# One tile of early routing in a fused scan and two-layer expert kernel: token table, first gathers and the clearing of the intermediate array moved into the attention block

## The chip, the cores and the metric

The kernel runs on one core of a Trainium2 chip. The metric is the device time of one execution in microseconds (us). The median of three runs of the kernel before is 961.78 us (958.2 to 963.59).

## The reference, cut to what matters

```python
def _attn_ref(q, k, v, a_re, a_im):            # q, k, v, a_re, a_im: (4, 8, 768, 48)
    mag = np.sqrt(a_re * a_re + a_im * a_im)
    scale = np.minimum(mag, 0.999) / (mag + 1e-06)
    a_re_n, a_im_n = (a_re * scale, a_im * scale)
    for t in range(S):                          # complex decay of a 48x48 state per head
        new_re = ar * S_re - ai * S_im
        new_im = ar * S_im + ai * S_re
        S_re, S_im = (new_re + k_t (x) v_t, new_im)
        y[:, :, t] = q_t . S_re

def _moe_ref(x, w_gate, w1, w2):               # x: (3072, 384), 8 experts, F = 1024
    logits = x @ w_gate
    expert_idx = np.argmax(logits, axis=1)
    gate_w = softmax(logits)[expert_idx]
    for e in range(E):
        mask = expert_idx == e
        out[mask] = gate_w[mask, None] * (np.maximum(x[mask] @ w1[e], 0.0) @ w2[e])

x = attn_out.transpose(0, 2, 1, 3).reshape(3072, 384)
x = _moe_ref(x, ...)                            # layer one
out = _moe2_ref(x, ...)                         # layer two: the same with logits + modality_bias[modality_id]
```

All of it is float32. Each token goes to one expert in each layer, and the layers run one behind the other.

## The kernel before, in words

The program has two blocks. In each, the five engines run instruction streams of their own that wait for one another through semaphores, and no engine enters the second block before all have left the first.

**The attention block** (`attention_stage`) goes through N = 12 tiles of 256 tokens; three tiles make a batch (G = 3), so the state is carried over two of three borders. A tile consists of two halves c of 128 rows. The decays, phases and scaled q and k ("hats") of a tile are made two to four tiles ahead, in pairs (`pair_a`, `pair_b`), on ACT, POOL and DVE. In tile m TensorE runs `add_states` (L750), the second `turn_back` of the tile before (L842), four blocks of scores (L768), each followed by a turn of the next tile's hats (L778), then two `answer`s (L821), and the first `turn_back`. DVE masks the scores (L619), updates the states and copies the answer (`copy_x`, L651) into `x_sb`, along with the logits of layer one; SP stores it into the intermediate array `x_dram[0]` (L244).

**Routing of layer one** is made in two steps, the first for the tokens of the first 8 tiles (16 columns of 128 tokens, `SOON`). Its steps are methods of `Route`: `choose` (best expert by token), `count_chosen` (TensorE counts by expert, L1000), `gates` and `spread` (place of each token, L1061 to L1114), `hots` (one-hot matrices, L1122 to L1135), `fill` (32 matmuls, L1012), `lists` (the token table, L1215 to L1225) and `order` (the expert of each slot, L1151 to L1207). In tile 9 (N - 3) DVE clears the shared arena and chooses; in tile 10 TensorE counts behind its answers and DVE runs `gates` and `spread` behind `copy_x`; in tile 11 DVE builds `hots`; `fill`, `order` and `lists` come last. ACT loads the weights of the first two experts at the ends of tiles 9 and 10 (L532, L536).

**The expert block** (`expert_layers`) runs up to 31 slots of 128 tokens in each layer. For a slot POOL gathers 128 rows by the table (L1458, three slots ahead, four buffers), TensorE turns them (L1672) and ACT copies them to `x_t` (L1510); 48 matmuls of `w1` follow (L1684), a ReLU, and 16 of `w2` (L1693); DVE scales the result (L1563), in layer one it also makes the second layer's logits (L1569), and POOL scatters the rows into the next array (L1473). Rows that no slot writes must be zero in `x_dram[1]`: POOL clears `blank`, SP writes it over the whole array (L1420), and POOL waits for that write (L1498) behind its first three gathers. The first eight slots (`WHOLE`) are full slots from the first routing step. In front of the first slot SP also loads `wg`, the second layer's gate weights in every partition (L1413), and the bias (L1416).

The order at the border of the blocks is written out by hand:

```python
                route.order(dve, table, 0)                        # DVE, end of the attention block
                copy_x(N - 1, 1)
                route.lists(dve, 1, table, 0, cells, ready)
...
                for j in range(AHEAD):                            # POOL, start of the expert block
                    gather(0, j, j)
                nc.gpsimd.memset(blank[:], 0.0).then_inc(blank_made, 1)
                route.prepare(pool, nc.gpsimd)
                pool.wait_ge(blanked, 16)
```

## Time and profile before

| | |
|---|---|
| Median of the runs | 961.78 us (958.2 to 963.59) |
| The profiled execution: its time, its span | 963.36 us, 961.7 us |
| TensorE busy | 865.3 us, 90% of the span |
| TensorE weight loads | 716.2 us, 74% |
| VectorE (DVE) | 449.0 us, 47% |
| ScalarE (ACT) | 295.3 us, 31% |
| GpSimd (POOL) | 299.3 us, 31% |
| Mean granted TensorE clock | 0.962 |
| Attention block | up to 324 us |
| First product of layer one | at 334.06 us |

The span runs from the first to the last instruction of the profiled execution, and all points in time below are counted from its start. "Releaser" is the instruction or transfer that ended an engine's idle time. Names that end in "q" (SPq, ACTq, POOLq) are an engine's sequencer; its DMA issues stand under them. The granted clock is a share of 2.4 GHz.

### The profile page before, as it was taken

The numbers are of one execution on the slowest core, as the hardware profiler recorded it, in microseconds if no ns is written. First come the engines' busy times: TensorE is split into PE (matmuls) and PEld (weight loads), VectorE is DVE, ScalarE is ACT, GpSimd is POOL, SyncE is SP. The second block draws the span as 40 slices with busy tenths as digits, with TensorE's granted clock in tenths as the row PEclk, the third lists the DMA queues.
The fourth block names the chain that finished last, engine by engine and source line by source line (L and its number), as shares of the span: only waits on it lengthen the run. The fifth ranks groups of instructions, "written<-read, shape, count | busy, mean of one in ns | idle before, by whom it ended". The sixth has DMA issues, their size and how long they took to land.

```text
span 961.7 us, 17453 instructions
## 1 busy us (share of the span) xinstructions
PE 865.3 (90%) x6130; PEld 716.2 (74%) x6131; DVE 449.0 (47%) x1133; ACT 295.3 (31%) x472; POOL 299.3 (31%) x334
## 2 busy tenths in 40 slices
PE   0469998989798599999999999998999999999994
PEld 0248887878697488878778887786888887788773
DVE  7677596876665539644334444864181000000000
ACT  6956776968342011111111111111110111111110
POOL 6563547455300221332222332142102222222221
PEclk9877999999899799999999999998999999999998
DMA  9243636632239484455644555535101141114320
GB/s 285 43 121 86 148 85 156 151 80 59 42 69 311 165 297 155 176 204 187 252 164 158 184 199 203 185 121 214 40 18 44 42 173 33 33 33 172 112 91 22
DMA packets 136235, 127.73 MB, mean 133 GB/s; under 512 B 95148, under 2 KB 122836, under 8 KB 136016
## 3 DMA queue, kind: packets, MB, share of 16 engines
q1 hardware_dynamic: 122928, 99.12, 33.0%
q0 software_dynamic: 7232, 21.05, 6.5%
q10 hardware_dynamic: 5984, 6.32, 2.0%
q8 instruction: 61, 1.00, 0.4%
q14 instruction: 30, 0.25, 0.1%
HBM read 107.59 MB, written 20.05 MB: 133 GB/s over the span
## 4 chain that ended last, share of the span: by engine, by line
PE 61%; DMA 3%; issue 1%; POOL 0%; SPq 0%; DVE 0%; POOLq 0%
PE e_ps_h L1684 30%; PE e_ps_y L1693 28%; DMA all_ring<-in_moe_w_dram 2%; PE e_ps_x L1672 2%; PE e_ps_t L1012 2%; DMA e_x<-x_dram,e_of 1%; POOL out_dram L1473 0%; SPq L1248 0%; DVE e_y L1563 0%; PE e_ps_r L1001 0%; PE e_ps_r L1000 0%; POOL e_of L1454 0%; POOLq L1374 0%; SPq L1410 0%; POOLq L1471 0%
## 5 line engine op out<-in xcount | busy, mean ns | idle before, releaser
L1684 PE MATMUL e_ps_h<-e_x_t,all_ring 128*128 128x128 f32 x2592 | 302.7, 277 | 1.7 <-DMA all_ring<-in_moe_w_dram 1.1
L1684 PEld LDWEIGHTS e_ps_h<-e_x_t,all_ring 128*128 128x128 f32 x2592 | 297.5, 194 | 3.2 <-issue 3.2
L1693 PE MATMUL e_ps_y<-all_ring,e_h 128*128 128x384 f32 x864 | 287.6, 486 | 0.0
L1693 PEld LDWEIGHTS e_ps_y<-all_ring,e_h 128*128 128x128 f32 x864 | 160.0, 190 | 100.2
L1521 ACT ACTIVATE e_h<-e_ps_h 128x512 f32<-128x512 f32 x108 | 64.5, 597 | 238.9 <-PE e_ps_h L1684 238.9
L1510 ACT COPY e_x_t<-e_ps_x 128x384 f32<-128x384 f32 x56 | 26.8, 478 | 298.0 <-PE e_ps_x L1672 298.0
L1569 DVE SCALAR_TENSOR_TENSOR e_terms<-e_y,e_wg 128x384 f32<-128x384 f32 x232 | 113.5, 553 | 1.3
L1473 POOL DMA_INDIRECT x_dram<-e_y,e_to x29 | 34.0, 1172 | 200.1 <-DVE e_y L1563 197.3
L1563 DVE TENSOR_SCALAR e_y<-e_ps_y,all_t1b_gate 128x384 f32<-128x384 f32 x17 | 10.5, 618 | 173.9 <-PE e_ps_y L1693 173.9
L1473 POOL DMA_INDIRECT out_dram<-e_y,e_to x25 | 25.5, 1019 | 193.2 <-DVE e_y L1563 191.5
L1458 POOL DMA_INDIRECT e_x<-x_dram,e_of x59 | 63.1, 1070 | 48.4 <-POOL e_of L1454 48.4
L1563 DVE TENSOR_SCALAR e_y<-e_ps_y,all_t0b_gate 128x384 f32<-128x384 f32 x21 | 13.0, 617 | 111.3 <-PE e_ps_y L1693 109.4
L774 PE MATMUL at_ps_s<-at_q_t,at_k_t 96*128 96x128 f32 x384 | 52.5, 281 | 7.9 <-DVE at_scores L619 5.8
L774 PEld LDWEIGHTS at_ps_s<-at_q_t,at_k_t 96*128 96x128 f32 x384 | 47.6, 195 | 10.0 <-issue 8.9
L796 PE MATMUL at_ps_s<-all_arena,at_suffix 128*128 128x384 f32 x24 | 13.1, 636 | 37.0 <-POOL all_arena L303 36.9
L1672 PEld LDWEIGHTS e_ps_x<-all_ident,e_x 128*128 128x128 f32 x168 | 22.1, 146 | 30.0 <-issue 14.3
L1672 PE MATMUL e_ps_x<-all_ident,e_x 128*128 128x128 f32 x168 | 29.1, 284 | 14.0 <-DMA e_x<-x_dram,e_of 9.4
L833 PE MATMUL at_ps_y<-at_scores,at_vs 128*64 128x128 f32 x384 | 37.5, 282 | 3.7 <-issue 3.7
L762 PE MATMUL at_ps_u<-at_vb,at_k_hat 128*96 128x96 f32 x384 | 39.1, 266 | 1.7 <-issue 1.7
L461 ACT COPY at_k_t<-at_ps_t 96x512 f32<-96x512 f32 x48 | 27.8, 580 | 41.3 <-PE at_ps_t L787 41.3
L762 PEld LDWEIGHTS at_ps_u<-at_vb,at_k_hat 128*96 128x96 f32 x384 | 38.0, 182 | 1.8 <-issue 1.8
L289 POOL TENSOR_TENSOR all_arena<-all_arena,all_ring 128x768 f32<-128x768 f32 x12 | 24.0, 2018 | 44.5 <-ACT all_arena L405 44.5
(319 smaller groups left out, 1048.4 us busy)
## 6 DMA issues: line engine op xcount, KB each, us to landing
all_ring<-in_moe_w_dram SPq DMA_DIRECT2D x38, 1536.0 KB, 9.4
all_ring<-in_moe_w_dram ACTq DMA_DIRECT2D x4, 1536.0 KB, 11.3
all_ring<-in_a_re_dram SPq DMA_DIRECT2D x12, 384.0 KB, 3.7
all_ring<-in_a_im_dram SPq DMA_DIRECT2D x12, 384.0 KB, 4.6
all_ring<-in_q_dram SPq DMA_DIRECT2D x12, 384.0 KB, 4.8
all_ring<-in_k_dram SPq DMA_DIRECT2D x12, 384.0 KB, 5.2
at_vb<-in_v_dram SPq DMA_DIRECT2D x24, 192.0 KB, 3.5
at_vs<-in_v_dram SPq DMA_DIRECT2D x48, 96.0 KB, 3.2
```

What stands on the lines that cost most here:

```text
L461: nc.scalar.copy(to[:, n % 2, f // 2 * 2:f // 2 * 2 + 2].rearrange("p h t -> p (h t)"), ps_t[i % 2][0:R, :]).then_inc(t_free, 1)
L762: last = nc.tensor.matmul(ps_u[0:R, at:at + R], k_hat[:, r, h, j].rearrange("p z d -> p (z d)"), vb[:, n % 2, :, h, j * D:(j + 1) * D], st ...
L774: last = nc.tensor.matmul(ps_s[i % 2][:, h * P:(h + 1) * P], k_t[:, n % 2, half * HP + h, at], q_t[:, n % 2, half * HP + h, at], start=Tru ...
L833: last = nc.tensor.matmul(ps_y[h % 2 * HALF:(h % 2 + 1) * HALF, pair * P:(pair + 1) * P], vs[:, n % 2, c, h], scores[:, c, h], start=True, ...
L1458: pool.indirect_dma_start(x[L][:, j], None, x_dram[L], bass.IndirectOffsetOnAxis(ap=of[L][:, j:j + 1], axis=0), bounds_check=bound).then_i ...
L1473: pool.indirect_dma_start(x_dram[L + 1], bass.IndirectOffsetOnAxis(ap=to[L][:, j:j + 1], axis=0), y[L][:, j], None, bounds_check=bound, oo ...
L1510: nc.scalar.copy(x_t[:, j % 2].rearrange("p c t -> p (c t)"), ps_x[j % 2][:, 0:KC * P]).then_inc(t_copied, 1)
L1521: nc.scalar.activation(h[:, b * FB:(b + 1) * FB].rearrange("p c t -> p (c t)"), ps_h[b][:], ACT.Relu).then_inc(h_act, 1)
L1569: last = nc.vector.scalar_tensor_tensor(out=terms[:, k], in0=y[L][:, j], scalar=1.0, in1=wg[:, k], op0=ALU.mult, op1=ALU.mult, accum_out=e ...
L1672: last = nc.tensor.transpose(ps_x[j % 2][:, c * P:(c + 1) * P], x[L][:, j, c * P:(c + 1) * P], const["ident"][:])
L1684: last = nc.tensor.matmul(ps_h[f // FB][:, f % FB * P:(f % FB + 1) * P], w1_sb[:, b, c, f * P:(f + 1) * P], x_t[:, j % 2, c], start=(c == ...
L1693: last = nc.tensor.matmul(ps_y[j % 2][:, 0:DO], h[:, f], w2_sb[:, b, f], start=(f == 0), stop=(f == FC - 1))
```

## The change

The early routing runs a tile's length sooner. In tile 10 TensorE counts ahead of the answers, into free columns of `ps_u` instead of `ps_t`; a semaphore `taken` keeps tile 11's `add_states` from that tensor until `spread` has copied the counts out, for which `spread` gets one copy more. `gates` and `spread` run before `copy_x(10, 0)`, and `hots` at the end of tile 10. In tile 11 `fill` comes behind the scores and ahead of the answers, and DVE runs `lists` and `order` before the first `copy_x`. POOL issues the first three gathers of layer one at its end of the attention block, behind waits for the table, for the stores of the first eight tiles and for the cleared array. Their buffers (`x0`, `of0`) move into the arena. The intermediate array `x_dram[1]` is cleared by three DMAs on ACT's queue at the ends of tiles 6, 7 and 8, from a part of `vb` that is always zero. SP no longer waits for the last stores at the end of the block; POOL does that at its hook at slot 5.

```diff
--- before.py
+++ after.py
@@ -55,7 +55,7 @@
-                    ready, first_expert):
+                    ready, first_expert, x_sb, stored, early, x_next):
@@ -121,7 +121,6 @@
-        x_sb = t_.sb("x", [P, 2, HP, R])
@@ -142,7 +141,6 @@
         qk_loaded = [t_.sem(f"qk_loaded{r}") for r in range(RING)]
         v_loaded = [t_.sem(f"v_loaded{r}") for r in range(2)]
         gate_loaded = t_.sem("gate_loaded")
-        stored = [t_.sem(f"stored{r}") for r in range(2)]
         made = t_.sem("made")
         moved = t_.sem("moved")
         rest = t_.sem("rest")
@@ -191,12 +189,14 @@
         cleared = t_.sem("cleared")
         ids_loaded = t_.sem("ids_loaded")
         coded = t_.sem("coded")
-        counts_in, cells_in = (t_turn["hat", N - 1, 2 * HP - 2 + i] for i in range(2))
-        spare = [ps_t[counts_in % 2][:, 256 * i:256 * i + route.spans[0] * E] for i in range(2)]
+        blanked = t_.sem("blanked")
+        counted_in, cells_in = N - 2, t_turn["hat", N - 1, 2 * HP - 1]
+        spare = [ps_u[:, 512 * i + HP * R:512 * i + HP * R + route.spans[0] * E] for i in range(2)]
         cells = ps_t[cells_in % 2][:, 0:3 * 32]
 
         MADE = 16
         REST = 4
+        PARTS = 3
 
         def flat(ap):
             return ap.rearrange("p h j d -> p (h j d)")
@@ -274,8 +274,6 @@
                             load_a(n + RING)
                             load_qk(n + RING)
                 store(N - 1, 1)
-                for r in range(2):
-                    sp.wait_ge(stored[r], 32 * N)
 
             @block.gpsimd
             def _(pool):
@@ -384,6 +382,19 @@
                 nc.gpsimd.affine_select(out=const["before"][:], in_=const["before"][:], compare_op=ALU.is_gt,
                                         fill=0.0, base=0, pattern=[[1, P]], channel_multiplier=-1).then_inc(rest, 1)
                 pool.wait_ge(rest, REST + 1)
+                seen = route.spans[0] * P
+                bound = pool.to_reg(seen - 1)
+                pool.wait_ge(blanked, 16 * PARTS)
+                for r in range(2):
+                    pool.wait_ge(stored[r], seen // TILE * 32)
+                pool.wait_ge(ready, 1)
+                for j in range(SLOTS_DEEP - 1):
+                    nc.gpsimd.tensor_copy(early["of"][:, j:j + 1], table["of"][:, j:j + 1])\
+                        .then_inc(early["of_copied"], 1)
+                    pool.wait_ge(early["of_copied"], j + 1)
+                    pool.indirect_dma_start(early["x"][:, j], None, x_dram[0:seen],
+                                            bass.IndirectOffsetOnAxis(ap=early["of"][:, j:j + 1], axis=0),
+                                            bounds_check=bound).then_inc(early["gathered"][j], 16)
 
             @block.scalar
             def _(act):
@@ -523,6 +534,13 @@
                     each((decay_of,), a)
                     if b:
                         nc.scalar.preload_act_table_set("natural_log_exp_and_others")
+                    if N - 4 - PARTS < m <= N - 4:
+                        part = B * S // P // PARTS
+                        at = (m - N + 3 + PARTS) * part
+                        rows = x_next.rearrange("(p r j) d -> p r (j d)", p=HALF, j=2)[:, at:at + part]
+                        act.wait_ge(zeroed, 7)
+                        act.dma_start(rows, vb[0:HALF, 0, 1].rearrange("p h d -> p (h d)").unsqueeze(1)
+                                      .to_broadcast([HALF, part, H * 2 * D])).then_inc(blanked, 16)
                     if m == N - 3:
                         act.wait_ge(cleared, 1)
                         rows = modality.bitcast(I32).rearrange("(i p j z) -> j p i z", p=HALF, j=2, z=2)
@@ -724,11 +742,15 @@
                     each((make_decay,), a)
                     for half in range(2):
                         mask(m, 1, half)
+                    if m == counted_in:
+                        route.gates(dve, 1, 0, route.spans[0])
+                        route.spread(dve, 1, True, 0, *spare)
+                    if m == N - 1:
+                        route.lists(dve, 1, table, 0, cells, ready)
+                        route.order(dve, table, 0)
                     each((exponents,), a[:1])
                     each((round_off, keep_part, make_abs), b[1:])
                     each((make_hats,), b[:1])
-                    if m == N - 1:
-                        route.hots(dve, 1)
                     copy_x(m, 0)
                     each((exponents,), a[1:])
                     if m == N - 3:
@@ -736,12 +758,9 @@
                         route.prepare(dve, nc.vector)
                         route.choose(dve, 0, route.spans[0], None, False)
                     if m == N - 2:
-                        route.gates(dve, 1, 0, route.spans[0])
-                        route.spread(dve, 1, True, 0, *spare)
                         make_code()
-                route.order(dve, table, 0)
+                        route.hots(dve, 1)
                 copy_x(N - 1, 1)
-                route.lists(dve, 1, table, 0, cells, ready)
 
             @block.tensor
             def _(pe):
@@ -869,6 +888,8 @@
                 pe.wait_ge(gate_loaded, 32)
                 for m in range(N):
                     a, b = pair_a(m), pair_b(m)
+                    if m == counted_in + 1:
+                        pe.wait_ge(route.taken, 2)
                     add_states(m)
                     each(sum_phase, b)
                     if m >= 1:
@@ -877,20 +898,22 @@
                         for half in range(2):
                             score(m, c, half)
                             turns(m, 2 * c + half, 2 * c + half + 1)
+                    if m == counted_in:
+                        pe.wait_ge(mid_made, m + 1)
+                        pe.wait_ge(state_made, states_until(m))
+                        route.count_chosen(pe, 1, *spare)
+                    if m == N - 1:
+                        pe.wait_ge(t_free, cells_in + 1)
+                        route.fill(pe, 1, cells)
                     answer(m, 0)
                     turns(m, 4, 6)
                     each(sum_decay, a[:1])
                     answer(m, 1)
                     turns(m, 6, 8)
-                    if m == N - 2:
-                        pe.wait_ge(t_free, counts_in + 1)
-                        route.count_chosen(pe, 1, *spare)
                     turn_back(m, 0)
                     each(sum_decay, a[1:])
                     each(sum_steps, a if m else SECOND)
                 turn_back(N - 1, 1)
-                pe.wait_ge(t_free, cells_in + 1)
-                route.fill(pe, 1, cells)
 
 
 class Carve:
@@ -966,6 +989,7 @@
+        self.taken = sems.sem("taken")
@@ -1070,8 +1094,10 @@
         tiles, end = self.tiles[:, g], self.end[:, g]
         dve.wait_ge(self.chosen_ready, turn)
         dve.wait_ge(self.ranked, turn)
+        nc.vector.tensor_copy(rank, within.rearrange("p (t e) -> p t e", e=E)).then_inc(self.taken, 1)
         self.then(dve, nc.vector.tensor_copy(in_tile, over
                                              .rearrange("p (t e) -> p e t", e=E)))
+        dve.sem_inc(self.taken, 1)
         self.then(dve, nc.vector.tensor_tensor_scan(upto.rearrange("p e t -> p (e t)"),
                                                     self.going[g][:].rearrange("p e t -> p (e t)"),
                                                     in_tile.rearrange("p e t -> p (e t)"), 0.0,
@@ -1091,8 +1117,8 @@
         self.then(dve, nc.vector.scalar_tensor_tensor(
             out=upto, in0=self.start[:].unsqueeze(2).to_broadcast([P, E, T]), scalar=float(P),
             in1=upto, op0=ALU.mult, op1=ALU.add))
-        self.then(dve, nc.vector.tensor_tensor(rank, upto.rearrange("p e t -> p t e"),
-                                               within.rearrange("p (t e) -> p t e", e=E), ALU.add))
+        dve.wait_ge(self.taken, 2 * turn)
+        self.then(dve, nc.vector.tensor_tensor(rank, rank, upto.rearrange("p e t -> p t e"), ALU.add))
         if whole:
             self.then(dve, nc.vector.scalar_tensor_tensor(
                 out=self.numer[:, 0:T], in0=end.unsqueeze(1).to_broadcast([P, T, E]), scalar=float(P),
@@ -1263,7 +1289,7 @@
-def expert_layers(nc, x_dram, w1s, w2s, weights, tables, const, w_gate, bias, first, ready0):
+def expert_layers(nc, x_dram, w1s, w2s, weights, tables, const, w_gate, bias, first, ready0, stored, early):
@@ -1285,16 +1311,15 @@
     NEST = (28, 24)
     with ExitStack() as ctx:
         t_ = Tools(nc, ctx, "e_")
-        of = [t_.sb(f"of{L}", [P, DEEP], I32) for L in range(2)]
+        of = [early["of"], t_.sb("of1", [P, DEEP], I32)]
         to = [t_.sb(f"to{L}", [P, DEEP], I32) for L in range(2)]
-        x = [t_.sb(f"x{L}", [P, DEEP, DX]) for L in range(2)]
+        x = [early["x"], t_.sb("x1", [P, DEEP, DX])]
         y = [t_.sb(f"y{L}", [P, DEEP, DO]) for L in range(2)]
         x_t = t_.sb("x_t", [P, 2, KC, P])
         h = t_.sb("h", [P, FC, P])
         wg = t_.sb("wg", [P, E, DO])
         terms = t_.sb("terms", [P, E, DO])
         eight = t_.sb("eight", [P, E])
-        blank = t_.sb("blank", [P, 1, DX])
         logit = t_.sb("logit", [P, NSLOT, E])
         token = t_.sb("token", [P, NSLOT])
         is_m = t_.sb("is_m", [P, NSLOT])
@@ -1318,11 +1343,11 @@
-        of_copied = [t_.sem(f"of_copied{L}") for L in range(2)]
+        of_copied = [early["of_copied"], t_.sem("of_copied1")]
-        gathered = [[t_.sem(f"gathered{L}{j}") for j in range(DEEP)] for L in range(2)]
+        gathered = [early["gathered"], [t_.sem(f"gathered1{j}") for j in range(DEEP)]]
@@ -1333,8 +1358,6 @@
-        blank_made = t_.sem("blank_made")
-        blanked = t_.sem("blanked")
@@ -1416,9 +1439,6 @@
                 sp.dma_start(bias_sb[:].rearrange("p m e -> p (m e)"),
                              bias.rearrange("m e -> (m e)").unsqueeze(0).to_broadcast([P, NM * E]))\
                     .then_inc(bias_loaded, 16)
-                sp.wait_ge(blank_made, 1)
-                sp.dma_start(x_dram[1].rearrange("(p r) d -> p r d", p=P), blank[:].to_broadcast([P, N // P, DX]))\
-                    .then_inc(blanked, 16)
                 for k in range(2, E):
                     load_next(0, k, k, tables[0][0]["ends"][0:1, k - 2:k - 1])
                 sp.wait_ge(ready[0], 2)
@@ -1477,6 +1497,8 @@
                 def hook(L, n):
                     if (L, n) == (0, WHOLE - AHEAD):
                         pool.wait_ge(ready[0], 2)
+                        for r in range(2):
+                            pool.wait_ge(stored[r], N // TILE * 32)
                     if (L, n) == (0, 27):
                         pool.wait_ge(ready[1], 1)
                         for j in range(DEEP):
@@ -1491,11 +1513,7 @@
                             pool.wait_ge(scattered[0][j], issued)
                             pool.sem_inc(waited, 1)
 
-                for j in range(AHEAD):
-                    gather(0, j, j)
-                nc.gpsimd.memset(blank[:], 0.0).then_inc(blank_made, 1)
                 route.prepare(pool, nc.gpsimd)
-                pool.wait_ge(blanked, 16)
                 for L in range(2):
                     slots(pool, L, slot, None, None, hook)
 
@@ -1779,15 +1797,25 @@
         ready = t_.sem("ready")
         soon = make_table(carve, "t0a_", NSLOT, E)
 
+        x_sb = t_.sb("x_out", [P, 2, H // 2, 2 * D])
+        stored = [t_.sem(f"stored{r}") for r in range(2)]
+        early = {
+            "of": carve.sb("of0", [P, SLOTS_DEEP], I32),
+            "x": carve.sb("x0", [P, SLOTS_DEEP, DX]),
+            "of_copied": t_.sem("of_copied0"),
+            "gathered": [t_.sem(f"gathered0{j}") for j in range(SLOTS_DEEP)],
+        }
+        assert carve.at <= arena.shape[1]
+
         def first_expert(sp, e):
             load_expert(sp, weights, e, e, w1_1, w2_1)
 
         attention_stage(nc, q, k, v, a_re, a_im, w_gate_1, x_dram[0], const, ring, arena, first, ids, code, modality,
-                        soon, ready, first_expert)
+                        soon, ready, first_expert, x_sb, stored, early, x_dram[1])
         tables = ((soon, make_table(t_, "t0b_", NSLOT, E)),
                   (make_table(t_, "t1a_", NSLOT, E), make_table(t_, "t1b_", NSLOT, E)))
         expert_layers(nc, (x_dram[0], x_dram[1], out), (w1_1, w1_2), (w2_1, w2_2), weights, tables, const,
-                      w_gate_2, bias, first, ready)
+                      w_gate_2, bias, first, ready, stored, early)
 
 
 # ---- launch: one core; inputs and outputs as the reference has them ----
```

## Rows read from the trace of the kernel before

**Rows 1.** The page, chain that ended last: shares of the span by engine.

```profile
PE 61%; DMA 3%; issue 1%; POOL 0%; SPq 0%; DVE 0%; POOLq 0%
```

**Rows 2.** Chain in order of time: start us, us, what.

```profile
325.70 6.08 DMA e_x<-x_dram,e_of
...
331.82 0.90 PE e_ps_x L1672 x3
...
334.06 7.77 PE e_ps_h L1684 x48
...
346.99 0.33 PE e_ps_x L1672 x3
347.32 5.36 PE e_ps_h L1684 x48
...
662.92 4.40 issue
```

**Rows 3.** Timeline of TensorE: start us, us, what, [idle before <- releaser].

```profile
301.50 2.93 PE L762 MATMUL at_ps_u<-at_vb,at_k_hat 128*96 128x96 f32 x32 [1.68 <-issue]
...
309.16 2.02 PE L774 MATMUL at_ps_s<-at_q_t,at_k_t 96*128 96x128 f32 x16 [2.02 <-DVE at_scores L619]
...
317.71 1.11 PE L848 MATMUL at_ps_n<-at_spread,at_y_t 112*128 112x104 f32 x8 [0.84 <-DVE all_logit L657]
318.65 3.73 PE L1012 MATMUL at_ps_t<-all_arena 128*128 128x96 f32 x32
```

**Rows 4.** Timeline of DVE, tiles 10 and 11 and the new block.

```profile
299.86 0.56 DVE L656 COPY at_x<-at_ps_n 128x384 f32<-128x384 f32 x1 [7.03 <-PE at_ps_n L848]
...
307.30 0.55 DVE L636 TENSOR_TENSOR at_mid<-at_carry,at_ps_u 96x384 f32<-96x384 f32 x1
...
313.75 2.35 DVE L1135 TENSOR_TENSOR all_arena<-all_row,all_arena 128x1024 f32<-128x1024 f32 x2
...
322.42 0.26 DVE L1215 COPY all_arena<-at_ps_t 128x96 f32<-128x96 f32 x1 [2.02 <-PE at_ps_t L1012]
...
323.80 0.18 DVE L1225 TENSOR_SCALAR all_arena<-all_arena 128x31 int32<-128x31 int32 x1
331.98 0.27 DVE L1650 MEMSET e_logit<- 128x248 f32 x1 [8.01 <-DMA e_bias<-n_moe_modality_bias_dram]
```

**Rows 5.** Timeline of POOL, its first instruction of the expert block.

```profile
324.58 0.18 POOL L1454 COPY e_of<-all_arena 128x1 int32<-128x1 int32 x1 [75.21 <-POOLq L204]
```

**Rows 6.** DMA issues: what, queue, count, KB each, median us to landing.

```profile
x_dram<-e_blank SPq DMA_DIRECT2D x1, 4608.0 KB, 15.6
```

**Rows 7.** Timeline of ACT, tiles 7, 8 and 9.

```profile
231.90 0.59 ACT L468 COPY at_y_t<-at_ps_y 128x512 f32<-128x512 f32 x1 [1.34 <-PE at_ps_y L837]
...
242.21 1.58 ACT L446 ACTIVATE all_ring<-all_ring 128x768 f32<-128x768 f32 x2
...
288.36 0.31 ACT L993 ACTIVATE all_arena<-all_arena 128x128 f32<-128x128 f32 x1 [5.30 <-issue]
```

**Rows 8.** Line 575, 240 to 252 us: ns min/median/max, first and last start.

```profile
L575 DVE TENSOR_TENSOR all_arena<-all_ring x2: 544/3100/5655, 243.1 to 248.7; 128x384 f32<-128x384 f32 x2
```

**Rows 9.** Line 236, 289 to 300 us: the last load of v.

```profile
L236 SPq DMA_DIRECT2D at_vs<-in_v_dram x1: 952/952/952, 288.5 to 288.5; - x1
...
DMA to landing us min/median/max: 12.9/12.9/12.9
```

**Rows 10.** Timeline of SP, the last two stores.

```profile
320.33 1.09 SPq L244 DMA_DIRECT2D x_dram<-at_x  x2
```

**Rows 11.** Windows: us, busy by engine, granted clock, DMA share, GB/s.

```profile
300.00:310.00 10.00, 6.48 (x63) 6.35 (x64) 8.72 (x33) 0.00 (x0) 0.00 (x0) 1.00 0.94 344
```

**Rows 12.** Windows of TensorE alone: us, busy, granted clock, DMA share, GB/s.

```profile
663.00:667.30 4.30, 0.00 (x0) 0.88 0.62 205
...
322.40:325.00 2.60, 0.00 (x0) 0.99 0.05 12
325.00:328.00 3.00, 0.00 (x0) 0.50 0.87 248
```

## Prediction

> **What bounds the kernel now.** I read the page first: its chain by engine [rows 1] is nearly all TensorE, DVE, POOL and SP have 0%, and the largest DMA shares are expert weights and one gather. So time can only be won where TensorE stands still or runs at a low clock. Then the chain in order of time [rows 2]: from 334.06 on the expert layers run back to back (48 products of `w1` in 5.36 us, then 16 of `w2`), except between 325.70 and 334.06, where a gather (6.08 us), two turns and a wait lead to the first products. Those take 7.77 us instead of 5.36. The stretch before it I read engine by engine in the timelines. In the last attention tile (m = 11, called N - 1 in the code) TensorE starts `add_states` at 301.50, loses 2.02 us to DVE's masks before the third block of scores, and ends with 32 `fill` matmuls, 3.73 us from 318.65 [rows 3]. DVE can only then run `lists` (322.42 to 323.98) [rows 4]; behind the end of the block POOL's first copy is at 324.58 [rows 5], its first gather at 325.70, and the rows land at 331.8, beside the 1.5 MB load of `wg`. The path is fill, lists, block end, gather, turn: TensorE does nothing for over nine microseconds, and its clock falls.
>
> **Blank of the middle array.** Removed: SP's one transfer of 4.6 MB, 15.6 us from issue to landing [rows 6], and POOL's wait for it. That wait holds back no matmul, since POOL's first three gathers stand ahead of it; gain 0. Added: three transfers of 1.5 MB on ACT's queue, at the ends of tiles 6, 7 and 8, each some 5.2 us if it goes at the old rate (15.6 / 3). Issuing costs ACT time. Nearest rows: four issues held ACT for 5.30 us at 288.36, 1.3 each [rows 7]; the bound below is about nothing, as an issue to a free queue can lie in an idle gap. I take 1.3, three times. Tile 6: ACT is full there, but a lag of 1.3 us is made up in the idle 1.34 us before 231.90 [rows 7]; what TensorE needs meanwhile, the copies of turned hats, is two turns ahead. Tile 7: the issue sits ahead of the two arctans (242.21, [rows 7]), which `add_turn` waits for and then all of TensorE. But the first `add_turn` takes 5.66 us where the second takes 0.54 [rows 8]: in that time POOL scales q and k, and DVE gets through only when POOL is done. Starting it 1.3 us later eats into 5.1 us that are lost anyway. Tile 8: nothing of ACT is due. Sum 0, and if that cover were gone 1.3 to 2.6 us. The transfers also compete with SP's loads of v. The row nearest is the last v load for tile 11, issued at 288.5, which landed 12.9 us later [rows 9] because 3 MB of weights went beside it, and half of those bytes give tile 10's v some 5 us more than it takes now; it has over 6 us of slack. 0, bound +1.
>
> **Routing in tile 10.** The counts move ahead of the answers (two small bf16 matmuls), and `gates` and `spread` (6.4 us, and one more copy of 0.3 us) move ahead of `copy_x(10, 0)`. DVE has a hole of 7.03 us exactly there (the row of 299.86, [rows 4]). After it stand `make_code` and `hots` (0.4 and 4.3 us, the latter ending with the 2.35 us at 313.75 of [rows 4]) where before stood 6.8 us. So DVE is ready for tile 11 at about 305.0 instead of 307.30. TensorE doesn't start tile 11 sooner: 301.50 is the landing of v (288.5 + 12.9, [rows 3, 9]), and that load isn't touched. But the idle 2.02 us before the third scores go, since DVE now keeps up: -2.0. The new wait for `taken` stands ahead of `add_states(11)` and is met some 6 us earlier; 0. If `spread` ran over the hole, `copy_x(10, 0)` and tile 11's DVE work would be queued behind it; there is 0.3 us of room, and what exceeds it costs nothing until DVE is later than the 305.4 at which tile 11 first needs it; price at most 1.
>
> **Fill, lists and order in tile 11.** `fill` moves from the end to behind the scores: it starts at about 311.1 - 2.0 = 309.1 and takes 3.73, to 312.8. Everything behind it on TensorE (answers, `turn_back`) is that much later. The last `turn_back`, 317.71 + 1.11 = 318.82 before, ends at 318.82 - 2.02 + 3.73 = 320.5 [rows 3]. DVE runs `lists` at 312.9 to 314.4 and `order` (2.2 us) to 316.6, in a hole that ends only when the first `turn_back` does (about 318.6); 0. What is late next is `copy_x(11, 1)` (0.56 us, to 321.2) and SP's two stores, whose issue takes 1.09 us behind the copy [rows 10]: 322.3. The wait of SP for the landing of all stores is gone, moved to POOL's hook at slot 5, long past. From the last instruction of a block to the first of the next is 0.60 us (323.98 to 324.58, [rows 4, 5]); that gives 322.9 for TensorE's first turn.
>
> **The gathers.** POOL has idled for 75 us before its first copy [rows 5]; its new waits (blank parts, stores of tiles 0 to 7) are met by then. `lists` ends at 314.4, the copy and the gap before the first gather take 1.1 us as now (324.58 to 325.70), so the three gathers are issued at 315.6, 317.8 and 320. Landing needs between 3 us and the 6.08 of [rows 2], which had `wg` beside it; I take 3.2, as nothing but two small stores moves. The first is there at 319 to 321.7, at either end before 322.9. So the gather leaves the path: turn at 322.9 instead of 331.82, **-8.9 us**.
>
> **Clock.** TensorE stood from 322.4. The granted clock was still 0.99 until 325.0 and 0.50 (1.2 instead of 2.4 GHz) behind it, into the first products; in the later idle stretch of 663 to 667.3 the mean was 0.88, so it fell there after some 3.3 us. Over the idle 2.02 us of tile 11 it stayed 1.00 [rows 11, 12]. The new gap is 320.5 to 322.9, 2.4 us, between these, nearest to the one that cost nothing. I take the clock as held. Then the 48 products cost 5.36 instead of 7.77, **-2.4**, and the way from first turn to first product, 2.24 us (0.90 of it the first turn, [rows 2]), becomes 1.2 with two turns of a little over the 0.33 that one adds at 346.99: **-1.0**. If it falls, both are lost.
>
> **First slots.** SP issues `wg` and bias 1.7 us sooner, and TensorE is 10 us sooner. DVE waited for the bias until 331.98 [rows 4]; now until about 330.3, and it is ready for the first y at some 337, while slot 0 ends at 324.1 + 10.5 = 334.6. With two PSUM buffers TensorE needs that y evicted only when slot 2 writes, at about 351; 0. ACT's exponent waits for DVE until about 335.4 and the next ReLU is due at 337.5: cover 2 us, price of what exceeds it. In the later `spread`s the extra copy (0.3 to 0.4 us) lies in DVE's own time; and the chain has no wait on DVE anywhere [rows 1]; 0.
>
> **Sum.** -8.9 - 2.4 - 1.0 = -12.3 us. Profiled: 961.7 - 12.3 = 949.4 span, and with the 1.7 us that lie around it (963.36 against 961.7) 951.1. The profiled run stands 1.6 us above the median of the runs shown, 961.78, so the forecast for the median is 961.78 - 12.3 = **949.5 us**.
>
> **Rivals.** (a) *The clock falls in the new gap.* For: 2.4 us is close to the 2.6 after which it was seen at 0.50. Against: the row with 2.02. Only 8.9 is gained: 952.9. (b) *TensorE's entry into the new block has a price that the gather's wait hid.* All that is seen of entering is POOL and SP, 0.6 us; TensorE was held till 331.8 whatever its own start cost. At the start of the next layer it stood for 4.40 us of "issue" [rows 2]. Taking that in place of 0.6 costs 3.8, and the clock goes with it (3.4): 956.7; half of it without the clock: 951.4. Against: that place follows nested branches, this one doesn't. A rule of the Trainium skill bears on it (Runtime: NRT & Kernel Launch, section Instruction fetch mechanics): instructions are fetched ahead in order, and a taken branch to a page that isn't held must wait for a fetch. By that rule the entry to the slot's code would stall here as at 662.92, and the time be the 956.7 of before; the trace agrees so far as that wait has no other releaser. (c) *The expert layers' own preparations become the bound:* less room for ACT's exponent behind the bias load. Each microsecond over the 2 us of cover costs one; bias landing at 7 us again gives no cost, 4 us later gives 951.5. (d) *Slower: ACT stands still until each blank transfer is taken up.* SP and ACT issues were held where queues were full (ACT's 5.30, [rows 7]). It would bite at tiles 6 and 7. If ACT were held for the transfer's length of 5.2 us, tile 6 would cost 3.9, tile 7 0.1 (5.1 is covered), tile 8 some 1.4, less than half of the gain: 954.9. It decides from about 9 us held per transfer: 7.7 + 3.9 + 5.2 = 16.8, giving 966.3. Against: the same bytes in one issue didn't hold SP. (e) *The change doesn't do what it says:* gathers land after 322.9, if `lists` is late or POOL slow. That must be over 4 us off; a gather landing at 326 gives 3 back and the clock: 956.
>
> **How the numbers follow.** Forecast 0.48; (a) 0.22; (b) 0.14; (c) 0.05; (d) 0.04 at its slow end and 0.02 at its mild one; (e) 0.05. The range: the forecast less the 2.7 us by which half of the spread of the runs shown can move a median, so 946.8, up to the end of (b), 956.8; outside are the slow end of (d) and some tails, 0.15. A measurement of this kernel tells 0.5%, 4.8 us, from no change. Below 957.0 lie the forecast, (a), nearly all of (b), (c) and (e): 0.90. Within: 0.06. Slower: 0.04.
>
> **What would show it.** Right: first turn at 322 to 323.5 with no DMA as its releaser; first gather issued near 315.6 and landed by 320; no idle before the third scores of tile 11; clock 1.00 through the gap and 5.4 us for the first 48 products; 12 us shift of every later slot. Wrong: an "issue" wait of several microseconds ahead of the first turn (b), a clock of 0.50 (a), idle TensorE at 218 to 256 beyond what is there now (d), `copy_x(10, 0)` later than 300. The whole forecast falls if attention itself gets longer ahead of 301.5.

## The result, and the profile after

The median of 11 runs is 955.52 us (951.97 to 959.08), that of the kernel before 961.34 us (956.25 to 963.59, 11 runs). The ratio of the two, after to before, is 0.9943, with a 95% interval of 0.9922 to 0.9964: faster by 5.8 us, or 0.6%, where 12.3 had been forecast. The profiled execution took 955.81 us with a span of 954.1, so 7.6 less than the 961.7 before. The same kernel again, against 34 runs of the one before:

> The changed kernel once more, as a common reference. Theory A (the trace's shift of 7.6 us is the change's whole worth, and what is missing to the forecast of 12.3 is TensorE's clock at two gaps, the block border and the wait for v in tile 11): ratio to the kernel before 0.992 to 0.994, and the first 48 products of layer one again take about 8.0 us, the gap before the first turn about 2.9 us. Rival B (the profiled pair was a lucky one and the change is worth under 4 us): ratio above 0.996.

It gave a median of 954.68 us (948.42 to 955.81, 11 runs), ratio 0.9921 (0.9895 to 0.9948), span 954.0. I take the gain to be 5 to 8 us, which is the size to explain; the two intervals together reach from 3.5 to 10 us. The profiled run of before stood 2.0 us above its median, which is why the two profiles differ by more than the medians do.

The chain of the changed kernel in order of time at the border of the blocks (start us, us, what), which answers to [rows 2]:

```profile
323.37 0.02 ACTq L1522
323.39 0.52 issue
323.91 0.69 PE e_ps_x L1690 x3
...
325.93 7.99 PE e_ps_h L1702 x48
...
339.07 0.33 PE e_ps_x L1690 x3
...
443.53 11.43 DMA all_ring<-in_moe_w_dram
...
655.35 4.60 issue
```

The gather is no longer in it. The first turn comes at 323.91 (before: 331.82), 7.91 us earlier; the first product at 325.93 (334.06), 8.13 earlier. But the products take 7.99 us, not 5.36, so that slot 2's turn is 7.92 us earlier (346.99 before). At the one load of expert weights in the chain the lead shrinks by 0.42: the load took 11.01 us before and takes 11.43. The 4.40 us at the start of layer two became 4.60. The span ends 7.6 ahead.

TensorE's timeline in the last tile and at the border, which answers to [rows 3]:

```profile
300.79 4.27 PE L781 MATMUL at_ps_u<-at_vb,at_k_hat 128*96 128x96 f32 x32 [2.65 <-DMA at_vs<-in_v_dram]
304.89 1.06 PE L867 MATMUL at_ps_n<-at_spread,at_y_t 112*128 112x104 f32 x8
305.79 3.98 PE L793 MATMUL at_ps_s<-at_q_t,at_k_t 96*128 96x128 f32 x32
309.60 3.71 PE L1036 MATMUL at_ps_t<-all_arena 128*128 128x96 f32 x32
...
319.90 1.11 PE L867 MATMUL at_ps_n<-at_spread,at_y_t 112*128 112x104 f32 x8 [0.90 <-DVE all_logit L675]
323.91 0.69 PE L1690 MATMUL e_ps_x<-all_ident,all_arena 128*128 128x128 f32 x3 [2.90 <-ACTq L1522]
```

The scores now run without a break (the idle 2.02 us is gone) and `fill` follows at once. But `add_states` takes 4.27 us for the same 32 matmuls that took 2.93, behind a wait for v of 2.65 instead of 1.68. TensorE came to this wait 1.68 us sooner than before (298.14 against 299.82), v only 0.71 sooner (300.79 against 301.50). Most of that lead isn't the change's: at the start of tile 10 this profile already stood 1.21 us ahead (281.90 against 283.11), in code that is nearly the same up to there.

DVE's timeline, which answers to [rows 4] (`lists`, which writes the new table, begins with line 1241; before, it began at 322.42):

```profile
298.30 0.56 DVE L674 COPY all_x_out<-at_ps_n 128x384 f32<-128x384 f32 x1
...
301.35 2.35 DVE L1161 TENSOR_TENSOR all_arena<-all_row,all_arena 128x1024 f32<-128x1024 f32 x2
...
313.35 0.26 DVE L1241 COPY all_arena<-at_ps_t 128x96 f32<-128x96 f32 x1 [2.86 <-PE at_ps_t L1036]
```

`spread` fits into the hole of 7.03 us and `copy_x(10, 0)` follows without idle time. `hots` ends at 303.7 (forecast 305.0), `lists` starts 0.45 later than forecast.

The windows of TensorE (start:end, us, busy, granted clock, DMA share, GB/s), which answer to [rows 11, 12]:

```profile
300.00:300.50 0.50, 0.00 (x0) 0.72 0.97 311
300.80:305.00 4.20, 4.20 (x33) 0.66 0.99 376
...
322.00:324.00 2.00, 0.09 (x1) 1.00 0.61 171
324.00:326.00 2.00, 1.54 (x7) 0.53 0.89 289
326.00:330.00 4.00, 4.00 (x19) 0.50 0.77 301
```

The clock fell twice where I had it held. In the wait for v it fell while TensorE stood (0.72 over the half microsecond from 300.00; the mean over `add_states` is 0.66). At the border it was still 1.00 up to 324.00, and fell only when TensorE was at work again, behind a gap of 2.90 us: 0.53 over the next 2 us, and 0.50 over more than half of the first products.

POOL's timeline at the border, which answers to [rows 5], and the instructions of POOL and SP at the end of the block (line 204, queried as a source: ns min/median/max, then first and last start). The DRAIN is the instruction with which each engine ends the block, and at the event semaphores behind it the engines meet:

```profile
315.91 1.23 POOL L395 DMA_INDIRECT all_arena<-x_dram,all_arena  x1 [0.63 <-POOL all_arena L392]
317.63 1.05 POOL L395 DMA_INDIRECT all_arena<-x_dram,all_arena  x1 [0.28 <-POOL all_arena L392]
319.15 1.04 POOL L395 DMA_INDIRECT all_arena<-x_dram,all_arena  x1 [0.27 <-POOL all_arena L392]
323.45 0.48 POOL L1005 MEMSET r_going<- 128x176 f32 x2 [3.26 <-POOLq L204]
```

```profile
L204 POOLq DRAIN  x1: 3917/3917/3917, 318.9 to 318.9; - x1
...
L204 SPq DRAIN  x1: 374/374/374, 322.8 to 322.8; - x1
L204 SPq EVENT_SEMAPHORE  x1: 17/17/17, 323.3 to 323.3; - x1
```

The gathers are issued at 315.9, 317.6 and 319.15 (forecast: 315.6, 317.8, 320) and no turn waits for one. But POOL now stands in a DRAIN at the end of the block until 322.8. SP's ends at 323.2, and the first semaphores of line 204 come right behind it.

### The profile page after: what moved, and what is told of

Its sections match the earlier page's. It is cut to its first block, busy times and chain, and to the rows that moved or that the text cites. A ratio compares the mean times of both kernels' runs of the same rounds, so it can differ in the third digit from the quotient of the medians.

```text
span 954.1 us, 17463 instructions
## 1 busy us (share of the span) xinstructions
PE 865.5 (91%) x6130; PEld 716.6 (75%) x6131; DVE 450.7 (47%) x1137; ACT 295.5 (31%) x472; POOL 299.4 (31%) x333
## 4 chain that ended last, share of the span: by engine, by line
PE 62%; DMA 2%; issue 1%; POOL 0%; SPq 0%; DVE 0%; POOLq 0%; ACTq 0%
PE e_ps_h L1702 30%; PE e_ps_y L1711 28%; DMA all_ring<-in_moe_w_dram 2%; PE e_ps_x L1690 2%; PE e_ps_t L1036 2%; POOL out_dram L1493 0%; SPq L1274 0%; DVE e_y L1581 0%; PE e_ps_r L1025 0%; PE e_ps_r L1024 0%; POOLq L1397 0%; SPq L1433 0%; POOLq L1491 0%; ACTq L1522 0%
## 5 line engine op out<-in xcount | busy, mean ns | idle before, releaser
L1702 PE MATMUL e_ps_h<-e_x_t,all_ring 128*128 128x128 f32 x2592 | 302.6, 277 | 2.4 <-DMA all_ring<-in_moe_w_dram 1.4
L1478 POOL DMA_INDIRECT e_x<-x_dram,e_of x28 | 30.1, 1074 | 23.4 <-POOL e_of L1474 23.4
L1478 POOL DMA_INDIRECT all_arena<-x_dram,all_arena x28 | 29.7, 1061 | 22.5 <-POOL all_arena L1474 22.5
L301 POOL TENSOR_TENSOR all_arena<-all_arena 128x768 f32<-128x768 f32 x12 | 31.5, 2640 | 14.7 <-DVE all_arena L569 14.7
```

Source lines behind the costliest of these rows:

```text
L301: nc.gpsimd.tensor_tensor(tot_l[:, n % 2], both[0], both[1], ALU.add).then_inc(tot_made, 1)
L1478: pool.indirect_dma_start(x[L][:, j], None, x_dram[L], bass.IndirectOffsetOnAxis(ap=of[L][:, j:j + 1], axis=0), bounds_check=bound).then_i ...
L1702: last = nc.tensor.matmul(ps_h[f // FB][:, f % FB * P:(f % FB + 1) * P], w1_sb[:, b, c, f * P:(f + 1) * P], x_t[:, j % 2, c], start=(c == ...
```

## The experiments

### The gathers without the rest, and the rest without the gathers

`gathers_in_block_two` is the changed kernel with its three early gathers put back at the start of POOL's stream in the expert block.

```diff
                 pool.wait_ge(ready, 1)                           # end of the attention block
-                for j in range(SLOTS_DEEP - 1):
-                    nc.gpsimd.tensor_copy(early["of"][:, j:j + 1], ...)
...
-                    pool.indirect_dma_start(early["x"][:, j], ...)
...
+                for j in range(AHEAD):                           # start of the expert block
+                    nc.gpsimd.tensor_copy(of[0][:, j:j + 1], ...)
...
+                    pool.indirect_dma_start(x[0][:, j], ...)
                 route.prepare(pool, nc.gpsimd)
```

> The changed kernel with the first three gathers put back to the start of the expert block; early table, early blank and everything else stay. The gather is then on the path again: copy and gap 1.3 us, 3.2 to 6.1 us to landing with the wg load beside it. Theory A (the early gathers carry the gain): first turn at about 323.4 + 1.1 + 6.1 = 330.6 instead of 323.9, so 5 to 7 us slower than the changed kernel, ratio to before about 0.999 to 1.000. Rival C (the gain comes from routing that ends sooner, the gather would be hidden by the block's own start): under 2 us slower than the changed kernel.

Median 959.8 us (12 runs), ratio 0.9991 (0.9965 to 1.0016). From its chain in order of time:

```profile
325.19 6.43 DMA all_arena<-x_dram,all_arena
...
331.66 0.90 PE e_ps_x L1690 x3
...
333.89 6.21 PE e_ps_h L1702 x32
```

The gather is on the path again, 6.43 us, and the first turn is at 331.66, as before (331.82). The medians show no gain (the interval leaves room for at most 0.35%, 3.4 us). So the routing moved up by a tile and the blank parts aren't seen to bring anything by themselves; they make early gathers possible.

Without early gathers POOL's DRAIN, too, is as short as it was in the kernel before, 51 ns in both:

```profile
L204 POOLq DRAIN  x1: 51/51/51, 316.1 to 316.1; - x1
```

`blank_alone` is the kernel before, with the middle array cleared by ACT's three transfers instead of SP's one.

```diff
+                    if N - 4 - PARTS < m <= N - 4:
+                        act.dma_start(rows, vb[0:HALF, 0, 1]...to_broadcast(...)).then_inc(blanked, 16)
...
-                sp.dma_start(x_dram[1]..., blank[:].to_broadcast([P, N // P, DX]))
...
-                pool.wait_ge(blanked, 16)
```

> The kernel before with one part of the change alone: the intermediate array is cleared by three DMAs on ACT's queue at the ends of tiles 6, 7 and 8, in place of SP's one in the expert block. Prediction's term: 0, since ACT's issue time lies in idle gaps and under POOL's scaling; ratio 0.999 to 1.001. Rival D (the issues or the traffic of 4.6 MB delay attention, which would explain what is missing): 1.5 to 4 us slower, ratio 1.002 to 1.004, with TensorE's add_states of tile 8 or 9 later in the trace.

Median 961.81 us (12 runs), ratio 1.0005 (0.9984 to 1.0026). In the changed kernel an issue holds ACT's queue for 0.58 to 0.70 us, half of the 1.3 taken, and a part lands after 9.6 us. The terms set at nothing (SP's write gone, ACT's issues, the traffic beside v) come to nothing together, with an interval from 1.5 us faster to 2.5 us slower; no run takes them one by one.

Its tile 11, in which TensorE's code is that of the kernel before, has a row that bears on the clock:

```profile
299.69 4.46 PE L772 MATMUL at_ps_u<-at_vb,at_k_hat 128*96 128x96 f32 x32 [1.45 <-issue]
```

Here a wait of 1.45 us, shorter than the 1.68 of the kernel before, was followed by matmuls as slow as in the changed kernel (4.46 against 4.27, where the kernel before had 2.93). So the kernel before can lose its clock at this place too, and its profile, with 2.93, may have been a lucky one.

### The clock at the border

`filler_at_border` adds three matmuls behind the last `turn_back`, whose result nobody reads (a filler, to shorten the gap).

```diff
                 turn_back(N - 1, 1)
+                for _ in range(3):
+                    nc.tensor.matmul(ps_u[:, 0:352], ident[:], spread[:].rearrange("p k w -> p (k w)")[:, 0:352],
+                                     start=True, stop=True)
```

> The changed kernel with three more matmuls of 128x352 behind the last turn_back of the attention block, whose results nobody reads: TensorE's idle 2.9 us before the first turn become about 1.2. Theory A: the granted clock stays 1.00 over the border, the first 48 products take 5.4 instead of 8.0 us, and the kernel is 3 to 3.5 us faster than the changed one, ratio to before about 0.990. Rival E (the clock falls anyway, since these gaps aren't what decides it, or the time comes back at a later wait): no difference to the changed kernel.

Median 953.66 us (12 runs), ratio 0.9923 (0.9898 to 0.9947), beside 0.9921 for the unchanged kernel in the same comparison. TensorE's timeline, and two stretches of its chain:

```profile
318.79 1.96 PE L918 MATMUL at_ps_u<-at_spread,all_ident 128*128 128x352 f32 x6
321.85 0.52 PE L1693 MATMUL e_ps_x<-all_ident,all_arena 128*128 128x128 f32 x3 [1.10 <-ACTq L1525]
...
323.70 5.60 PE L1705 MATMUL e_ps_h<-e_x_t,all_ring 128*128 128x128 f32 x48 [0.34 <-issue]
```

```profile
334.79 5.36 PE e_ps_h L1705 x48
...
659.43 1.73 issue
```

The filler did its work: the 48 products take 5.60 us instead of 8.00, the two turns 0.52 each instead of 0.68 and 0.87. Slot 2's products start at 334.79, in `again` at 339.55, so 4.76 us sooner; 2.20 of these were there at the last `turn_back` already (317.84 against 320.04), since this run's attention block ran ahead. The filler's own share is 2.56 us. But the span is only 2.2 us shorter in all. 1.73 us went in a stop of TensorE within the first products of layer two, where `again` stops for 0.41, and the weight load took 11.85 instead of 11.26. The local gain is plain in the profile, and the medians don't show it.

`two_fillers` adds to this the filler ahead of tile 11 that is described below.

> The changed kernel with filler matmuls at both of TensorE's gaps, the wait for tile 11's v and the border; nothing else moves. Theory A: add_states 2.9 us and the first 48 products 5.4 to 5.6 us, 4 us less than the changed kernel ahead of slot 1, ratio to before about 0.989. Rival E: both are seen in the trace, and the ratio stays at 0.992.

Median 955.62 us (12 runs), ratio 0.9945 (0.9916 to 0.9974). `add_states` took 2.93 us. At the border the gap behind the filler was 1.05 us and yet the products took 7.22. Windows of TensorE:

```profile
322.00:324.00 2.00, 1.04 (x6) 1.00 0.80 209
324.00:326.00 2.00, 1.74 (x8) 0.56 0.97 356
326.00:330.00 4.00, 4.00 (x31) 0.79 0.48 187
```

The turns still ran at full clock (0.52 us each), then it fell, with TensorE half busy in 322 to 324. The same filler stands in four runs. In two profiles the products took 5.60 us (`filler_at_border`, `later_and_filler`), in two they didn't (7.22 here, 7.16 in `all_three`); without a filler they took 6.68 us or more in all six profiles with early gathers. The Trainium skill (TensorE: Matmul & The Clock Gate, section Part 1: The HAM clock gate) says that the number of slow matmuls of one kernel varies from run to run, because the monitor's window isn't aligned with the kernel. The 5.60 and 7.22 us behind nearly equal gaps (1.10 and 1.05 us) fit that; no run here shows the reason.

### The wait for v in tile 11

`filler_at_v_wait` puts three such matmuls ahead of the `taken` wait of tile 11; it has a single time.

```diff
                     if m == counted_in + 1:
+                        pe.wait_ge(t_free, t_turn["hat", N - 1, 2 * HP - 1] + 1)
+                        for _ in range(3):
+                            nc.tensor.matmul(ps_t[0][:, 0:352], ident[:],
+                                             spread[:].rearrange("p k w -> p (k w)")[:, 0:352], ...)
                         pe.wait_ge(route.taken, 2)
```

> The changed kernel with three matmuls of 128x352 in TensorE's wait for tile 11's v, whose results nobody reads; nothing else moves. If the clock is lost through that gap, add_states of tile 11 takes 2.9 us instead of 4.1 to 4.3 and everything up to the border comes 1.3 us sooner. If the clock falls for another reason (the heavy DMA traffic of the weights), it still takes over 4 us.

953.96 us, span 952.3. TensorE's timeline:

```profile
299.72 2.93 PE L781 MATMUL at_ps_u<-at_vb,at_k_hat 128*96 128x96 f32 x32 [0.61 <-DMA at_vs<-in_v_dram]
...
307.20 3.71 PE L1041 MATMUL at_ps_t<-all_arena 128*128 128x96 f32 x32
```

From the start of `add_states` to that of `fill` it is 7.48 us, in the changed kernel 8.81 (300.79 to 309.60): 1.33 us, all of them in `add_states`. The clock was 1.00 over it (299.70 to 302.70), with the DMA engines as busy as in the changed kernel (share 1.01 against 0.99). So the slow `add_states` was the clock, and the traffic alone doesn't lower it. `two_fillers` repeats the 2.93.

`weights_later` takes the wait itself away: ACT issues the first expert's weights, which share the DMA engines with v, later in tile 10.

```diff
                     copy_hats(m, 4, 6)
+                    if m == N - 2:
+                        act.wait_ge(hats, 40)
+                        first_expert(act, 0)
...
-                        first_expert(act, 0)                     # was at the end of tile 9
```

> The changed kernel with the weights of expert 0 loaded one tile later (ACT issues them behind the fifth and sixth copies of tile 10's turns instead of at the end of tile 9), so that tile 11's v isn't behind 3 MB of weights. Theory A says that TensorE's 2.65 us wait for v and the low clock behind it (32 matmuls in 4.1 instead of 2.8 us) cost time: the wait goes, add_states starts at about 298.2 and takes 2.9 us, but DVE, busy with hots until 303.7, is late next, so the border comes only 2 us sooner; ratio to before about 0.990. Rival F (the weights, moved, hold up the gathers or the first slot, landing at 317): no gain or a loss against the changed kernel.

Median 952.82 us (6 runs), ratio 0.9913 (0.9884 to 0.9943). TensorE's timeline and windows:

```profile
296.87 2.88 PE L782 MATMUL at_ps_u<-at_vb,at_k_hat 128*96 128x96 f32 x32
...
304.36 2.12 PE L794 MATMUL at_ps_s<-at_q_t,at_k_t 96*128 96x128 f32 x16 [1.90 <-DVE at_scores L638]
306.28 5.28 PE L1037 MATMUL at_ps_t<-all_arena 128*128 128x96 f32 x32
```

```profile
304.30:306.30 2.00, 1.94 (x17) 0.96 1.03 424
306.30:309.00 2.70, 2.70 (x15) 0.50 1.02 396
```

The wait for v is gone and tile 11 starts 3.9 us sooner, but `hots` on DVE ends only 1.1 us sooner (302.6 against 303.7), so the wait for DVE's masks is back with 1.90 us, and behind it the clock fell: `fill` took 5.28 us instead of 3.71. This row speaks against the row on which I had built. There an idle 2.02 us cost nothing, here a shorter one is followed by 0.50, and it came after TensorE had worked for almost 2 us at full clock again (0.96 over the first window). The ratio is the lowest of all, but its interval overlaps that of `again`.

`later_and_filler` is `weights_later` and the border filler.

> weights_later (weights of expert 0 one tile later) with the three filler matmuls at the border. Both gave a little each. If gains ahead of the layers arrive at the end, the first 48 products take 5.4 to 5.6 us and the ratio to before is 0.987 to 0.989, the best so far; rival E (given back at weight loads and in the first slot of layer two): 0.991 or more.

Median 953.51 us (12 runs, 946.06 to 958.24), ratio 0.994 (0.9909 to 0.9972) in a comparison in which the kernel before had 959.34. Its profile was the shortest of all, span 947.3, with products of 5.60 us; 3.4 us of that were attention that happened to be ahead (`add_states` of tile 10 at 278.49, in the changed kernel 281.90). Its ratio is no better than the changed kernel's. But its tile 11 has something to say; TensorE's timeline:

```profile
302.06 2.02 PE L794 MATMUL at_ps_s<-at_q_t,at_k_t 96*128 96x128 f32 x16 [1.89 <-DVE at_scores L638]
303.91 3.71 PE L1040 MATMUL at_ps_t<-all_arena 128*128 128x96 f32 x32
```

The same gap at the same place of the same code as in `weights_later`, 1.89 against 1.90 us, and here `fill` stayed fast (3.71 against 5.28). A gap of this length may cost the clock or not.

### The end of the block

`later_and_answer_first` is `weights_later` with `hots` moved behind the masks of tile 11 and the first answer ahead of `fill`, so that nothing on TensorE waits for DVE's one-hot matrices early.

```diff
-                        route.hots(dve, 1)                       # DVE, end of tile 10
...
                     if m == N - 1:
+                        route.hots(dve, 1)
                         route.lists(dve, 1, table, 0, cells, ready)
...
+                    answer(m, 0)                                 # TensorE
                     if m == N - 1:
                         route.fill(pe, 1, cells)
-                    answer(m, 0)
```

> As weights_later, and hots moved from the end of tile 10 to behind the masks of tile 11, with the first answer ahead of fill. DVE is then free when tile 11 starts at 298.2, and the answer lies beside hots. Theory A (each microsecond taken out of the tiles before the border arrives at the border, as nothing else is late there): scores end at about 304, fill 308.5 to 312, border 4 us sooner than in the changed kernel, ratio to before 0.987 to 0.989. Rival: lists comes at 312 to 313.6 as before, so the third gather lands at about 322 and the first slots wait; no better than weights_later.

Median 956.14 us (10 runs), ratio 0.9941 (0.9917 to 0.9965). TensorE started `add_states` at 298.19, 2.6 us sooner than in the changed kernel, and the first turn is 2 us later. Its timeline, and line 204:

```profile
309.72 5.41 PE L1037 MATMUL at_ps_t<-all_arena 128*128 128x96 f32 x32 [2.03 <-DVE all_arena L1162]
...
319.86 1.11 PE L868 MATMUL at_ps_n<-at_spread,at_y_t 112*128 112x104 f32 x8 [1.75 <-DVE all_logit L676]
325.88 0.87 PE L1691 MATMUL e_ps_x<-all_ident,all_arena 128*128 128x128 f32 x3 [4.92 <-ACTq L1523]
```

```profile
L204 POOLq DRAIN  x1: 4419/4419/4419, 320.7 to 320.7; - x1
...
L204 SPq DRAIN  x1: 374/374/374, 322.7 to 322.7; - x1
```

Again a wait of 2.03 us for DVE and a clock that fell behind it (5.41 for `fill`); `two_early_gathers` and `all_three` repeat it (2.02 and 2.03 us, 5.41 both). And at the end of the block SP was done at 323.1, but POOL's DRAIN lasted until 325.1; all engines' semaphores come at 325.2 and 325.3. The last gather had been issued at 320.96, late because `lists` was.

`two_early_gathers` is this kernel with the third gather put at POOL's start of the expert block, behind a wait for the stores; it has a single time.

```diff
-                for j in range(SLOTS_DEEP - 1):
+                for j in range(SLOTS_DEEP - 2):
...
+                gather(0, AHEAD - 1, AHEAD - 1)                  # start of the expert block
                 route.prepare(pool, nc.gpsimd)
```

> later_and_answer_first with only two of the three early gathers in the attention block and the third at POOL's start of the expert block. In later_and_answer_first the block's end waits for POOL's drain (320.7 + 4.4 = 325.1 us) while SP's is done at 323.1. If that drain follows from the early gathers, the border moves with the last of them: POOL's drain ends 1.5 us sooner against the end of the attention work, so that the time from the last turn_back's end (321.0) to the first turn (325.9) goes from 4.9 to 3.4 us. If the drain has another cause, it stays at 4.9.

956.91 us, span 955.2. Line 204 and TensorE's timeline:

```profile
L204 POOLq DRAIN  x1: 4210/4210/4210, 320.4 to 320.4; - x1
...
L204 SPq DRAIN  x1: 379/379/379, 323.9 to 323.9; - x1
```

```profile
325.39 1.86 PE L1694 MATMUL e_ps_x<-all_ident,all_arena 128*128 128x128 f32 x6 [3.23 <-ACTq L1526]
```

The idle time ahead of the first turn fell from 4.92 to 3.23 us, and POOL ends 0.3 us behind SP instead of 2.0. The last `turn_back` was 1.2 us later than in `later_and_answer_first`, so the total doesn't show it. The DRAIN is thus tied to the gathers in flight: it ends 2.9 us behind the end of the last one's issue here (321.69 to 324.6), 3.1 in `later_and_answer_first` (322.00 to 325.1), 2.6 in the changed kernel (320.19 to 322.8). The gathers themselves landed at most 3.5 us after the start of their issue in the changed kernel and at most 4.0 in `later_and_answer_first`: by 322.7 and 325.0, just ahead of the DRAIN's end. This wait is the price of a gather issued late in a block: where it ends behind SP's DRAIN, as in `later_and_answer_first`, all five engines pay it.

`all_three` adds to `later_and_answer_first` the border filler, and drops the wait for `t_copied` of the first two turns.

```diff
-                    pe.wait_ge(t_copied, count(n - 2 + BASE[L], credit=2))
+                    if L or not isinstance(n, int) or n >= 2:
+                        pe.wait_ge(t_copied, count(n - 2 + BASE[L], credit=2))
```

> As later_and_answer_first, with the three filler matmuls at the border and without the wait for t_copied ahead of the first two turns of layer one (nothing has been copied by then). Theory A: clock 1.00 over the border, 48 products in 5.4 to 5.6 us, first turn 0.4 us sooner: 7 us less than the changed kernel at the end of the first slot, some of it given back later (filler_at_border gave back 0.7 at a weight load and 1.8 in the first slot of layer two); ratio to before 0.984 to 0.987. Rival E (what is won ahead of the layers is given back at the weight loads): ratio as that of the changed kernel, 0.992.

Median 956.75 us (12 runs), ratio 0.9945 (0.992 to 0.997). POOL's DRAIN ended at 323.1 and the first turn came at 323.66, now with POOL's end of the block and not ACT's credit as its releaser:

```profile
323.66 0.52 PE L1695 MATMUL e_ps_x<-all_ident,all_arena 128*128 128x128 f32 x3 [1.23 <-PEq L204]
```

The products took 7.16 us even so. The filler itself ran slow here (3.42 us against 1.96), behind a gap of 1.75 us ahead of the last `turn_back`. Three remedies at once bring nothing that the medians show beyond the change itself.

## Why the prediction missed its size

**Where the time is won: right.** The gather left the path, and with it back in the second block no gain is seen (0.9991). The times of issue were off by 0.3, 0.2 and 0.9 us.

**"I take the clock as held": this step failed.** It rested on one row, an idle 2.02 us with a granted clock of 1.00. The gap at the border was 2.90 us, not 2.4, and the clock fell in it. The turns and the products cost 3.4 us, which I had counted as won: the way from first turn to first product took 2.02 instead of 1.2 (2.24 before), the products 7.99 instead of 5.36 (7.77 before). That is rival (a). Even for 2.4 the row was no bound: after gaps of 1.45 to 2.03 us the clock fell in eight of thirteen cases (listed in the last section). That the slow products come from the idle time at the border is shown by the two profiles in which the filler held the clock (5.60 us); in the other two it fell all the same.

**First turn at 322.9: 1.0 us late (323.91).** Half comes from tile 11. The 2.02 us of waiting for DVE went, as forecast, but the sum held the wait for v to be free of cost. v landed 0.7 us sooner, and the clock fell in the wait: +1.34 in `add_states`; `filler_at_v_wait` gives these back. That the wait was longer than before isn't the reason, as the clock fell at this place after 1.45, 1.76 and 1.86 us too (`blank_alone`, `filler_at_border`, `gathers_in_block_two`). The kernel before can lose the same time here, so how much of the 1.34 is the change's isn't shown. The last `turn_back` so ends at 321.01, 0.5 later than the 320.5 forecast. The other half is the block end, which I read from one pair of rows as 0.60. What counts is the last issue of SP: it ended at 322.71, then 0.1 us, SP's DRAIN of 0.37, the semaphores, and ACT's first instruction of the new block (it grants the semaphore count for which the first turns wait) with 0.52 us of "issue" behind it, 1.20 in all.

**The rivals.** (b), a price of several microseconds on entering the block, didn't show: the only "issue" ahead of the first turn is 0.52 us. The rule of the Trainium skill (Runtime: NRT & Kernel Launch, section Instruction fetch mechanics) that a taken branch to a page not held stalls TensorE's stream would have given 956.7; the trace shows no such stall here (0.52 us), and no run shows whether the page was already held. (c): DVE's bias arrives at 329.97 and ACT's exponent waits 0.42 us, in its own time. (d): no cost clear of noise, by `blank_alone`, and ACT was held for 0.70 us at most. (e): the last gather is issued 0.9 us sooner than forecast and no turn waits for it; only POOL's DRAIN behind it, which I didn't have, comes near the path (it ends 0.4 us ahead of SP's).

**The account.** -12.3 forecast, +3.4 for the clock at the border, +1.3 for that in tile 11, +0.6 for the block end, +0.4 for the slower weight load, +0.2 for layer two's start, makes -6.4. The profiles differ by 7.6; the rest is 0.7 us by which v landed sooner, and half a microsecond that I can't place. The 0.7 is luck of this pair of profiles, and the 1.3 may be in part: the kernel before got through two gaps of 1.68 and 2.02 us in tile 11 with its clock held. Attention itself lands anywhere within some 5 us from one profile to the next (tile 10's `add_states` starts between 278.49 and 283.38 us, in code that is nearly the same in all up to there), which is why single spans tell little and why both the medians' -5.8 and the -7.2 of `again` fit.

**What stays open.** No run shows what decides whether a gap of 1 to 2 us makes the clock fall. And that a clock won back at the border isn't seen in the medians (0.9923 beside 0.9921) is only partly traced: the stop in layer two's first products is one place where it was given back in the profiles of `filler_at_border` (1.73 us), `two_fillers` and `later_and_filler`. But it isn't tied to the border filler, as `filler_at_v_wait` has it with 1.86 us, and no run takes that stop away.

## What to carry to other kernels

A gather whose indices come from an earlier stage should be issued before the barrier between the stages: here this brought the first turn 7.9 us forward, and the rest of the change was preparation. Price a gap in TensorE's work of more than a microsecond with the clock lost, unless several rows of such gaps show it held: the one row on which the forecast stood was no guide. When an engine is sped up, ask which wait it will now meet earlier. Then look at what each engine must finish before a barrier, as an indirect transfer started just ahead of it holds up everybody.
